# Denominators inverted one pair later, operand sums and loads moved, and a quadrant's squares on ScalarE

**Profile.** How to read it: one execution, slowest core, us unless ns; L and a number is a source line. 1 busy time by engine, 2 the same in 40 slices (tenths; PEclk the granted TensorE clock), 3 DMA queues, 4 the chain that set the end, 5 groups by cost and what they waited for, 6 DMA issues and landing times.

```text
span 924.9 us, 16710 instructions
## 1 busy us (share of the span) xinstructions
PE 877.2 (95%) x6644; PEld 827.9 (90%) x6644; DVE 600.6 (65%) x775; ACT 383.7 (41%) x589; POOL 137.3 (15%) x135
## 2 busy tenths in 40 slices
PE   8889879999998799999999998999999779999998
PEld 7677668878888799999999997999999779999998
DVE  5545354566629756578868858777777885565561
ACT  4443334455544223233556544333344363444440
POOL 3367590020034202023000000000000000000000
PEclk9988898999999999999999999899999979999999
DMA  8776874634332433333785413636348884554531
GB/s 275 255 221 207 257 247 141 215 111 147 95 119 93 144 116 116 110 108 111 257 286 190 167 36 130 239 124 225 147 155 296 290 261 139 160 160 137 159 115 46
DMA packets 128333, 157.39 MB, mean 170 GB/s; under 512 B 33168, under 2 KB 97424, under 8 KB 127376
## 3 DMA queue, kind: packets, MB, share of 16 engines
q1 hardware_dynamic: 123152, 139.78, 46.4%
q0 software_dynamic: 5120, 16.78, 5.1%
HBM read 98.74 MB, written 57.79 MB: 169 GB/s over the span
## 4 chain that ended last, share of the span: by engine, by line
PE 71%; DMA 11%; DVE 7%; SPq 5%; issue 4%; POOL 1%; ACT 1%; DVEq 0%; POOLq 0%; ACTq 0%
PE banks L1295 41%; PE banks L1308 18%; DMA d_dram<-stage 4%; PE ps_kv L655 3%; PE ps_w L744 3%; DMA stage<-d_dram 2%; PE ps_proj L642 2%; PE ps_num L672 2%; DMA r_dram<-stage 1%; DMA stage<-r_dram 1%; DVE x_lo L160 1%; SPq L539 1%; DVE g_lo L160 1%; SPq L423 1%; PE ps_t L663 1%
## 5 line engine op out<-in xcount | busy, mean ns | idle before, releaser
L1295 PE MATMUL banks<-x_hi,w_hi 128*128 128x384 f32 x672 | 174.1, 340 | 14.5 <-ACT ex_first L1430 5.4
L1295 PE MATMUL banks<-x_lo,w_hi 128*128 128x384 f32 x672 | 172.6, 338 | 0.0
L1295 PE MATMUL banks<-x_hi,w_lo 128*128 128x384 f32 x672 | 172.2, 337 | 0.0
L1295 PEld LDWEIGHTS banks<-x_hi,w_hi 128*128 128x128 f32 x672 | 121.6, 190 | 19.2 <-issue 8.1
L160 DVE TENSOR_TENSOR g_lo<-g_raw,g_hi 128x1024 fp32r<-128x1024 f32 (+1 forms) x84 | 112.3, 1355 | 32.7 <-ACT g_hi L154 32.1
L1295 PEld LDWEIGHTS banks<-x_lo,w_hi 128*128 128x128 f32 x672 | 123.0, 190 | 0.0
L1295 PEld LDWEIGHTS banks<-x_hi,w_lo 128*128 128x128 f32 x672 | 123.0, 190 | 0.0
L154 ACT CAST g_hi<-g_raw 128x1024 fp32r<-128x1024 f32 (+1 forms) x84 | 95.4, 1158 | 33.9 <-DMA g_raw<-g_dram 26.2
L1308 PE MATMUL banks<-wo_hi,g_hi 128*128 128x256 f32 x504 | 73.0, 288 | 10.8 <-DVE g_lo L160 6.5
L1308 PEld LDWEIGHTS banks<-wo_hi,g_hi 128*128 128x128 f32 x504 | 66.4, 196 | 12.2 <-issue 9.8
L1308 PE MATMUL banks<-wo_lo,g_hi 128*128 128x256 f32 x504 | 72.1, 287 | 0.0
(11 more groups left out here) (122 smaller groups left out, 1305.5 us busy)
## 6 DMA issues: line engine op xcount, KB each, us to landing
g_raw<-g_dram SPq DMA_DIRECT2D x45, 512.0 KB, 4.5
g_raw<-g_dram SPq DMA_DIRECT2D x21, 768.0 KB, 4.4
g_dram<-gate_c SPq DMA_DIRECT2D x48, 192.0 KB, 1.9
g_dram<-ex_first SPq DMA_DIRECT2D x24, 384.0 KB, 3.0
g_dram<-ex_second SPq DMA_DIRECT2D x24, 384.0 KB, 3.8
w_raw<-in_w SPq DMA_DIRECT2D x28, 256.0 KB, 3.5
g_dram<-gate_sum SPq DMA_DIRECT2D x36, 192.0 KB, 1.9
k_raw<-in_kT SPq DMA_DIRECT2D x16, 320.0 KB, 3.9
```

Source lines behind the costliest of these rows:

```text
L1295: done = pe.matmul(bank, w, x, start=(i in (P1, P2, P5) and m == 0 and k == 0), stop=(m == 2 and k == inner - 1), skip_group_check=True)
```

**Starting point.**

| | us |
|---|---|
| time, median of 3 runs | 928.59 (925.67 to 929.49) |
| the profiled execution | 926.69, its span 924.9 |
| TensorE matmuls busy | 877.2 (95%) |
| VectorE busy | 600.6 (65%) |
| ScalarE busy | 383.7 (41%) |
| GpSimd busy | 137.3 (15%) |
| granted TensorE clock, mean | 0.97 of full speed |

**Reference program.**

```python
proj = x @ w_phi                                # for q and for k
proj = proj - max(abs(proj), axis=-1)
phi = concat([exp(proj), exp(-proj)])
num = phi_q @ (phi_k.T @ v)
den = phi_q @ sum(phi_k) + 1e-06
x = num / den                                   # 4 x 8 heads, 576 tokens each -> 2304 x 512
h = (x @ w1) * (x @ w2) @ w3 @ w_out            # 2304 x 512
r = maximum(h @ w_in, 0.0)                      # 2304 x 2048
out = (r * r) @ w_out2                          # 2304 x 512
```

**Change tried.** In attention the reciprocal of pair n-2, not n-1, is taken in pair n, right after the first shift, and `make_xt` follows at the pair's end; the transfers on SyncE are reordered to suit, and the denominators get two places in memory. The sums of the token blocks are split into two helpers, and VectorE makes the first two for the last set. In the expand stage ScalarE squares the third quadrant behind the rectifier, VectorE makes the sums of the first expand step half a step earlier. For the output stage operand places, loads and splits are reordered. The diff, cut:

```diff
-G2_SPLITS += [(k, i) for k in range(1, OUT_GROUPS) for i in (P1, P5, P7, P4, P2, P6, P3)]
+G2_SPLITS += [(1, i) for i in range(COMBOS)]
+G2_SPLITS += [(k, i) for k in range(2, OUT_GROUPS) for i in (P1, P5, P7, P4, P2, P6, P3)]
...
-                          [(46, 152), (164, 0), (115, 172), (196, 107), (131, 82), (139, 90), (66, 58)])
+                          [(46, 152), (164, 0), (115, 172), (196, 107), (131, 16), (139, 90), (66, 58)])
...
-                          [(103, 8), (192, 180), (12, 184), (16, 54), (20, 123), (98, 127), (147, 188),
+                          [(103, 8), (192, 180), (12, 184), (82, 54), (86, 123), (98, 127), (147, 188),
...
-def x_sums(pool, ff, s):
+def x_first_sums(engine, ff, s):
+    ...
+    x_loaded(engine, ff, s)
+    engine.tensor_tensor(t1, t3, b11, ALU.subtract).then_inc(x.summed, 1)
+    engine.wait_ge(x.summed, 4 * s + 1)
+    engine.tensor_tensor(t2, b22, t1, ALU.subtract).then_inc(x.summed, 1)
+def x_last_sums(pool, ff, s):
...
-            def results(n, s):
+            def first_den(n, s):
+                store_den(sp, ff, n - 1, 1 - s, 0, d_dram)
+            def last_den(n, s):
+                if not (isinstance(n, int) and n < 2):
+                    spread_rden(sp, ff, n - 2, r_dram)
                 store_den(sp, ff, n - 1, 1 - s, 1, d_dram)
-                load_den(sp, ff, n - 1, d_dram)
-                spread_rden(sp, ff, n - 1, r_dram)
+                load_den(sp, ff, n - 1, 1 - s, d_dram)
...
-            def two_pairs(i):
-                store_den(sp, ff, 2 * i - 1, 1, 0, d_dram)
+            def even_pair(i):
+                first_den(2 * i, 0)
                 load_qkv(2 * i + 1, 1, True)
-                store_x(sp, ff, 2 * i - 2, x_dram)
-                results(2 * i, 0)
+                store_x(sp, ff, 2 * i - 3, x_dram)
+                last_den(2 * i, 0)
...
             def pair(n, s, w=None, pieces=(), units=(), tokens=()):
                 shifted(n, kproj_done, neg_max_k, mk_done, zk, zk_done, ek_done, 2 * n)
-                if previous(n) and previous(n - 1):
-                    make_xt(dve, ff, n - 2, s)
+                if not (isinstance(n, int) and n < 2):
+                    invert_den(dve, ff, n - 2)
                 shifted(n, qproj_done, neg_max_q, mq_done, zq, zq_done, t_done, n)
...
-                if previous(n):
-                    invert_den(dve, ff, n - 1)
+                if not (isinstance(n, int) and n < 2):
+                    make_xt(dve, ff, n - 2, s)
...
-                if t > 0:
-                    store_sums(t - 1)
                 if s == 2 and n + 1 < UNIT_PAIRS:
                     freed(t, P6)
                     load_a22(sp, w1, n + 1, w1_dram[n + 1])
+                if t > 0:
+                    store_sums(t - 1)
...
+                if t == STEPS - 1:
+                    landed(t - 1)
+                    load_wo(P7)
...
-            store_blocks(STEPS - 1)
-            freed(STEPS - 1, P3)
-            load_wo(P7)
-            load_g2(1, P1)
-            load_wo(P4)
+            freed(STEPS - 1, P3)
+            load_wo(P4)
+            load_g2(1, P1)
+            store_blocks(STEPS - 1)
+            load_wo(P3)
             store_sums(STEPS - 1)
-            load_wo(P3)
...
                 if stage(q) == EXPAND:
                     act.activation(tiles(q)[2], y_bank(q), ACT.Relu).then_inc(c21_copied, 1)
+                    act.wait_ge(c21_copied, q - 2 * MIX_FIRST + 1)
+                    act.activation(tiles(q)[2], tiles(q)[2], ACT.Square).then_inc(c21_squared, 1)
...
             def c21(q):
-                if stage(q) == EXPAND:
-                    square(q, 2, c21_copied, q - 2 * MIX_FIRST + 1)
...
-                if t > EXPAND_FIRST + 1:
+                if t > EXPAND_FIRST:
                     expand_sums(t - 1)
...
-                c21(a)
                 if t == STEPS - 1:
                     g2_lo(dve, 0, P1)
-                c21(b)
...
-                if t == EXPAND_FIRST + 1:
-                    expand_sums(t - 1)
...
-        d_dram = nc.dram_tensor("d_dram", (2, 4, QUART), F32, kind="Internal").ap()
+        d_dram = nc.dram_tensor("d_dram", (2, 2, 4, QUART), F32, kind="Internal").ap()
```

More of the change, by code:

```diff
@@ L338, in x_loaded @@
         engine.wait_ge(ff.last_xt_made, 3)
-def x_sums(pool, ff, s):
+def x_first_sums(engine, ff, s):
+    x = ff.x1
+    b11, b21, t2, t1, t3, t4, b22 = (x.raw[x.slot(s, i)][:, :, :] for i in range(COMBOS))
+    x_loaded(engine, ff, s)
[3 more added lines that the diff above has]
+def x_last_sums(pool, ff, s):
     x = ff.x1
@@ L345, in x_sums @@
     x_loaded(pool, ff, s)
-    pool.tensor_tensor(t1, t3, b11, ALU.subtract).then_inc(x.summed, 1)
-    pool.wait_ge(x.summed, 4 * s + 1)
-    pool.tensor_tensor(t2, b22, t1, ALU.subtract).then_inc(x.summed, 1)
     pool.wait_ge(x.summed, 4 * s + 2)
@@ L404, in store_den, with load_den @@
     sp.wait_ge(ff.num_copied, 2 * n + c + 1)
-    sp.dma_start(d_dram[c], ff.num[s][0:P:QROWS, c, HALF:HALF + QUART]).then_inc(ff.den_stored, 16)
-def load_den(sp, ff, n, d_dram):
+    sp.dma_start(d_dram[s, c], ff.num[s][0:P:QROWS, c, HALF:HALF + QUART]).then_inc(ff.den_stored, 16)
+def load_den(sp, ff, n, s, d_dram):
     sp.wait_ge(ff.den_stored, 32 * (n + 1))
     sp.wait_ge(ff.den_done, n)
-    sp.dma_start(ff.den, d_dram.rearrange("c q (i e) -> (c q i) e", e=RUN)).then_inc(ff.den_loaded, 16)
+    sp.dma_start(ff.den, d_dram[s].rearrange("c q (i e) -> (c q i) e", e=RUN)).then_inc(ff.den_loaded, 16)
 def spread_rden(sp, ff, n, r_dram):
@@ L556, in load_piece @@
                 sp.dma_start(raw.slots[slot][:, :], src).then_inc(raw.loaded[slot], 16)
-            def results(n, s):
+            def first_den(n, s):
[3 more added lines that the diff above has]
+                    spread_rden(sp, ff, n - 2, r_dram)
                 store_den(sp, ff, n - 1, 1 - s, 1, d_dram)
-                load_den(sp, ff, n - 1, d_dram)
-                spread_rden(sp, ff, n - 1, r_dram)
+                load_den(sp, ff, n - 1, 1 - s, d_dram)
             load_piece(0, wout_dram[3], 1)
             load_piece(1, w3_dram[1], 2)
-            store_den(sp, ff, 0, 0, 0, d_dram)
+            first_den(1, 1)
             load_qkv(2, 0, True)
-            results(1, 1)
+            last_den(1, 1)
             load_w_top(sp, ff.w1, 0, w1_dram[0])
@@ L571, in sync, with odd_pair @@
             load_a22(sp, ff.w1, 0, w1_dram[0])
-            store_den(sp, ff, 1, 1, 0, d_dram)
+            first_den(2, 0)
             load_qkv(3, 1, True)
-            store_x(sp, ff, 0, x_dram)
-            results(2, 0)
-            store_den(sp, ff, 2, 0, 0, d_dram)
+            last_den(2, 0)
+            first_den(3, 1)
             load_qkv(4, 0, True)
             load_piece(1, w3_dram[2], PIECE_W3 + 2)
-            store_x(sp, ff, 1, x_dram)
-            results(3, 1)
-            def two_pairs(i):
-                store_den(sp, ff, 2 * i - 1, 1, 0, d_dram)
+            store_x(sp, ff, 0, x_dram)
+            last_den(3, 1)
+            def even_pair(i):
+                first_den(2 * i, 0)
                 load_qkv(2 * i + 1, 1, True)
-                store_x(sp, ff, 2 * i - 2, x_dram)
-                results(2 * i, 0)
-                store_den(sp, ff, 2 * i, 0, 0, d_dram)
+                store_x(sp, ff, 2 * i - 3, x_dram)
+                last_den(2 * i, 0)
+            def odd_pair(i):
+                first_den(2 * i + 1, 1)
                 load_piece(1, w3_dram[i + 1], PIECE_W3 + i + 1)
                 load_qkv(2 * i + 2, 0, True)
-                store_x(sp, ff, 2 * i - 1, x_dram)
-                results(2 * i + 1, 1)
+                store_x(sp, ff, 2 * i - 2, x_dram)
+                last_den(2 * i + 1, 1)
             with sp.Fori(2, 5) as i:
-                two_pairs(i)
+                even_pair(i)
+                odd_pair(i)
+            even_pair(5)
             for e in range(AHEAD_SETS):
@@ L599, in sync @@
             load_x(sp, ff, x_dram, 0)
[L600 to L603, removed]
+            odd_pair(5)
+            even_pair(6)
+            odd_pair(6)
+            even_pair(7)
+            first_den(PAIRS - 1, 1)
             store_x(sp, ff, PAIRS - 4, x_dram)
-            results(PAIRS - 2, 0)
-            store_den(sp, ff, PAIRS - 2, 0, 0, d_dram)
+            last_den(PAIRS - 1, 1)
             store_x(sp, ff, PAIRS - 3, x_dram)
-            results(PAIRS - 1, 1)
             sp.wait_ge(raw.lo, PIECE_W3 + KF1)
@@ L612, in sync @@
             store_den(sp, ff, PAIRS - 1, 1, 0, d_dram)
+            spread_rden(sp, ff, PAIRS - 2, r_dram)
+            store_den(sp, ff, PAIRS - 1, 1, 1, d_dram)
+            load_den(sp, ff, PAIRS - 1, 1, d_dram)
             store_x(sp, ff, PAIRS - 2, x_dram)
-            store_den(sp, ff, PAIRS - 1, 1, 1, d_dram)
-            load_den(sp, ff, PAIRS - 1, d_dram)
             spread_rden(sp, ff, PAIRS - 1, r_dram)
@@ L630, in gpsimd @@
                     w_sums(pool, ff.w1, 0)
-            x_sums(pool, ff, 0)
```

(53 more changed lines are left out.)

**Predicted.** TensorE was taken to bound the kernel, 877 of 924.9 us. The terms summed to 27 us, 928.6 - 27 = 901.6, and new waits at the seams made it 904 us, 8 in 10 between 891 and 918.

**After the run.** Run time went down by 3.3%.

The changed kernel takes 899.12 us (median of 4 runs, 892.52 to 907.98) against 928.32 us before (925.67 to 929.49). The ratio is 0.9666, with a 95% interval from 0.9606 to 0.9725; it leaves out the run of 907.98 us, which counts as disturbed. The profiled execution took 897.96 us, its span is 896.2 us, 28.7 us shorter than before.

A forecast was written before the change was run, and what follows sets the result against it.

The forecast's parts named there:

- four places: TensorE's gaps and low-clock stretches in attention and at the starts of the gate, expand and output stages: 11, 5, 5, 6 us.
- half of the 22 us above the steady pace: Attention, 60 to 140 us: 666 matmuls take 80 us, 656 later take 57; inverting a pair later regains half, 11 us.
- Gate: 5 us: Gate stage's start, 8 us idle from 272 to 325 us: two token sums to VectorE, weight load before stores, 5 us.
- 2 to 3 us back at the seams: Whole kernel: new waits at the seams give back some 2 to 3 us of the summed gain.
- Expand: 5 us: Expand stage's start: 5.4 us waiting for ScalarE's first copy, held by late sums; moving them half a step earlier gains 5 us.
- The squares on ScalarE are worth nothing by themselves in the rest of the stage: Rest of the expand stage: moved squares gain nothing by themselves; TensorE has no gap there and ScalarE has room.
- Output: 6 us: Output stage's start, 11.3 us idle: one weight block loads a step earlier, VectorE loses two squares, 6 us.
- The rival: Attention: make_xt last holds VectorE, delays maxima 2 us in each of 14 pairs; kernel near 935 us; slower 0.06.

**Why the prediction was right.**

The forecast was 904 us within 891 to 918; 899.12 us were measured. All four places that it named paid. But the sizes were off in both directions (11, 2 to 3, 5 and 6 us forecast, 9.8, 3.8, 8.9 and 6.2 measured), and attention's came in another way than the forecast said. That the sum came so close is in part luck.

The main cause of the measured outcome has two halves. Of the 28.7 us by which the profiled span fell from 924.9 to 896.2, 11.2 are time in which TensorE no longer stands idle (47.7 us before, 36.5 after): 6.9 in mix and expand, 3.7 in the output stage, 0.7 in the gate stage, none in attention. The other 17.5 us are TensorE's busy time, which fell from 877.2 to 859.7 us for the same 6644 matmuls, at a mean granted clock of 0.986 instead of 0.970: 9.9 in attention, 3.1 in the gate stage, 2.0 in mix and expand, 2.5 in the output stage. No single part carries the gain. The parts in attention, expand and output were each undone alone, and their stages went back to nearly their old length; the gate's part was not undone by itself.

**Attention: half of the 22 us above the steady pace, 11 us.** The forecast said that inverting a pair later takes the wait for the reciprocal out of SyncE's queue, and that half of the 22 us by which the stretch from 60 to 140 us lay above attention's steady pace comes back. It was 9.8 us in the profiled execution, and 3.3 to 5.1 in three other executions with the same attention, each the slowest of its kernel. The first step of the mechanism was right: SyncE's waits for the reciprocal fell from 41.4 to 0.5 us. The next was not: SyncE did not get through attention with less waiting (118.7 us before, 121.5 after, all its waits from 0 to 257 us together), and TensorE did not stand for a shorter time, 18.4 us in both. What fell is its busy time for the same matmuls; the columns are length, busy time and number of TensorE's matmuls, weight loads, VectorE, ScalarE and GpSimd, granted clock, DMA share and GB/s, before and after:

```profile
0.00:257.10 257.10, 238.73 (x2536) 197.61 (x2537) 137.59 (x140) 115.98 (x175) 92.74 (x111) 0.94 0.62 195
0.00:247.30 247.30, 228.87 (x2537) 188.26 (x2537) 133.33 (x138) 115.66 (x175) 92.97 (x111) 0.97 0.65 202
```

The clock was granted at half, 1.2 instead of 2.4 GHz, in four stretches of attention before and in two after. Each began in a gap of TensorE or just behind it, of 2.7 to 3.5 us before, of 7.3 and 3.0 us after. The stretches before, and after:

```profile
40.00:43.40 3.40, 3.19 (x28) 2.63 (x32) 0.75 (x3) 2.22 (x2) 0.00 (x0) 0.50 0.75 226
63.90:74.10 10.20, 10.00 (x63) 8.70 (x67) 6.73 (x9) 2.65 (x5) 5.36 (x7) 0.50 0.65 234
101.40:108.30 6.90, 6.90 (x45) 6.29 (x47) 1.16 (x2) 2.65 (x5) 6.43 (x8) 0.51 0.59 192
135.60:145.80 10.20, 8.62 (x51) 8.14 (x55) 1.98 (x5) 2.65 (x5) 4.65 (x6) 0.50 0.75 267
...
99.60:109.90 10.30, 5.17 (x52) 3.59 (x52) 6.25 (x7) 2.73 (x3) 4.29 (x7) 0.50 0.76 224
137.20:144.00 6.80, 5.82 (x54) 3.94 (x54) 4.03 (x5) 2.42 (x3) 0.00 (x0) 0.50 0.81 223
```

So matmuls ran for 28.7 us at half the clock before and for 11.0 after. If half of such time is lost, that is 8.9 of the 9.9 us, an estimate. The forecast had the clock in its 22 us, but its mechanism was shorter waiting. Other executions bear this out: with the old attention alone put back the clock was at half for 27.3 us of attention (30.7 before), TensorE was busy for 237.5 us and idle for 19.4, and the first gate product came at 256.9 us; in the four executions of the new attention the clock was at half for 17.1 to 23.9 us, and TensorE was busy for 228.9 to 232.8 us and idle for 18.4 to 21.4. Why the clock falls for a shorter time though TensorE stands as long stays open.

The reason given for counting only half, that the reciprocals still go through memory twice and SyncE still waits for those stores, was right, and that wait grew. SyncE now sends the store of the reciprocals right behind the next pair's loads, where the denominators' way through memory lay between them, and waits 54.4 us for 15 such stores, 3.6 us each, where it was 17.8 us for 14, 1.3 each. The chain of waits after shows the circle that one pair turns in; its columns are start, length and what (r_dram is the store and the load of the reciprocals, line 447 the multiplication, line 862 ScalarE's copy of the next numerators):

```profile
48.03 0.53 ACT stage L862
...
50.09 0.60 SPq L547
50.73 0.63 SPq L547
51.40 0.91 SPq L548
...
53.53 5.73 DMA r_dram<-stage
59.28 0.63 SPq L431
...
59.95 3.33 DMA stage<-r_dram
63.31 0.77 DVE stage L447
64.11 0.53 ACT stage L862
...
80.59 0.53 ACT stage L862
```

From copy to copy it is 16.1 and 16.5 us, 9.1 of the first being the round trip. Late in attention, where GpSimd is idle and the transfers move 107 GB/s instead of 233 to 237, the chain's projections come 14.0 us apart. When the broadcast took the reciprocals stored one pair earlier, which belong to another pair, so that SyncE need not wait for the store, the gate stage began at 237.7 us instead of 247.3, TensorE stood for 8.0 us instead of 18.4, and the kernel took 887.67 us (ratio to before 0.9537, 0.9475 to 0.9599). So most of the half that didn't come was held by the wait for that store. That the store is slow because it stands behind the loads fits the order of issue, and with the old order alone put back SyncE waited 23.9 us for 14 stores, 1.7 each; the place of the store was not tried by itself.

The Trainium skill, "DMA: Bandwidth & Descriptors", section on the anatomy of one DMA, which is told for transfers that GpSimd issues, says that a transfer's semaphore moves only once the last byte is confirmed in the target memory, and that this can be a surprisingly long delay where the target is HBM. These stores are SyncE's; the trace agrees that a small one can be dear, 3.6 us each on the mean after and 7.6 at the longest, but no run here tells the confirmation from the rest of the transfer.

**Gate: 5 us, and 2 to 3 us back at the seams.** The forecast gave two token sums to VectorE and put a weight load ahead of stores. Gain and loss are right in kind and low in size. With the old attention put back and all else changed, the gate stage took 188.1 us against 195.7, so the rest of the change is worth 7.6 us there; with the whole change it took 191.9, so 3.8 us go back (3.1 to 5.8 in all five executions that have it, 191.2 to 193.9 us). The seam fits the order of the work: the reciprocals of the last two pairs are a pair later, and VectorE stands for their broadcast with the next step's operands behind it. VectorE's waits from 247 to 300 us after:

```profile
DVE stage L447 <- DMA stage<-r_dram: 4.7, 1, 4.7
DVE x_raw L459 <- DMA stage<-r_dram: 3.7, 1, 3.7
```

**Expand: 5 us.** The sums of the first step come half a step earlier. This term was mis-sized; 8.9 us were measured. The wait of 5.4 us behind the late sums, which the forecast took, is gone. It left out the lower clock behind that wait: before, the clock was granted at 0.86 from 565 to 580 us, with 53 matmuls in those 15 us against 86 after, and the same matmuls of the stage were busy 2.0 us longer than after. It also left out the end of the stage, where TensorE stood 1.94 us before and 0.42 after. With the first step's sums put back alone, the wait came back with 4.4 us and a clock of 0.82, and mix and expand took 269.9 us against 263.1: 6.8 us.

**The squares on ScalarE are worth nothing by themselves in the rest of the stage.** In the middle that held: TensorE has no gap from 580 to 700 us with the squares on either engine. At the ends it did not quite: with the squares back on VectorE mix and expand took 266.0 us, 2.9 more, of which 2.2 show as gaps beside a VectorE that is busy nearly all the time, most of it at the end of the stage, 2.04 us. That kernel took 901.77 us, within the noise of 899.12.

**Output: 6 us.** 6.2 us were measured. With the old places and the old order alone the stage took 199.5 us against 193.9, and the wait for the split operands was 5.9 us again. The forecast counted two causes together, a weight block a step earlier and two squares less for VectorE; with the squares back on VectorE the stage took 194.4 us, so it was the loads and the order.

**The rival, that the multiplication at the pair's end holds VectorE and delays the next maxima.** It was real, though the 2 us in each of 14 pairs that the forecast gave it come from no row. After, VectorE waits 61.8 us for the broadcast, at the longest 13.6, and TensorE waits 15.2 us for the shifted K; both fell when SyncE no longer waited for the store, to 39.0 and 5.9 us. But before, VectorE stood 35.2 us for the broadcast and 47.5 us for the denominators, which it now waits for 2.5 us in all, and TensorE waited 16.0 us for the shifted Q and K. The new waits stand in the place of others as large, and the kernel did not become slower.

**What to carry to other kernels.**

When a kernel is bound by an engine that is 95% busy, list its gaps by place, and with each the stretch of lower clock around it. Read the two apart, before and after: here 17.5 of the 28.7 us were the same matmuls in less busy time, and in attention, where a wait of 41.4 us was removed, the idle time did not change at all. Moving work off another engine pays only where that engine ends last: the same squares were worth nothing in the middle of the stage and some 2 us at its seams. A queue that works in order can turn one removed wait into the next (41.4 us less for the reciprocal, 36.6 more for its store), so look at what now stands in front of the small transfer that the next pair hangs on.

**What the runs showed of the hardware.**

- The same small store of reciprocals, 14 or 15 times, held SyncE 1.3 us each in one order and 3.6 us in the other, with up to 7.6 us, though the kernel moved the same 157.39 MB in both. From issue to landing it took 1.5 us at the median in the one and 3.4 in the other.
- With 18.4 us of idle time in attention both times, TensorE ran matmuls at half its clock for 28.7 us in one order and for 11.0 us in the other (one execution of each).
- Around a gap of some 5 us TensorE's granted clock fell to 0.82 and 0.86 over 15 us, part of it at 1.2 instead of 2.4 GHz. The Trainium skill, "TensorE: Matmul & The Clock Gate", part on the clock gate, says that half rate is the state of rest and that activity lifts it; these stretches agree, with the half rate around a gap of 5.4 us before and of 4.4 us with the late sums.
- Two VectorE subtractions of 128x768 took 3.46 us before, while GpSimd was making sums of token blocks beside them, where one takes 0.95 us at the median.
- Executions with the same attention code differ most in attention: it ended at 247.3 to 253.8 us, while mix and expand stayed within 0.1 us.
